# Later first weight splits in the attention stage, and six wide fp32 products in place of 40 filler transposes before the experts

### What does this kernel compute?

```python
def _attn_ref(q, k, v, n_sink, window):          # batch 2, heads 8, seq 768, head_dim 64
    scores = scale * np.matmul(q, k.transpose(0, 1, 3, 2))
    keep = is_sink | in_window                   # 4 sinks, window 128
    scores = np.where(keep, scores, -1000000000.0)
    a = np.exp(scores - np.max(scores, axis=-1, keepdims=True))
    a = a / (np.sum(a, axis=-1, keepdims=True) + 1e-09)
    return np.matmul(a, v)

def _moe_ref(x, w_a, w_b, w_out):                # 1536 tokens, d_model 512, d_ff 1536
    return (x @ w_a) * (x @ w_b) @ w_out

def _moe2_ref(x, w_gate, w1, w2):                # 8 experts, d_ff 1024, cap = 1536 // 8
    logits = x @ w_gate
    ...                                          # highest logits first, until each expert is full
    for e in range(E):
        mask = assigned == e
        h = np.maximum(x[mask] @ w1[e], 0.0)
        out[mask] = h @ w2[e]
```

### Which lines change?

The pieces of the first two weight blocks are split behind duos 10, 15, 20, ... 45 (ScalarE) and 12, 17, ... 47 (GpSimd), counted from zero, where it was 3, 9, ... 45 and 5, 11, ... 47. The fillers before the experts become products of the identity with a tile of `y`, 128x128 by 128x512 in fp32, two where there were 12 transposes and four where there were 28. The 14 transposes at the start and the 15 among the first duos stay.

```diff
-    HIGH_AT = {QT * j + 3: divmod(j, PIECES) for j in range(2 * PIECES)}
-    LOW_AT = {QT * j + 5: divmod(j, PIECES) for j in range(2 * PIECES)}
+    HIGH_AT = {5 * j + 10: divmod(j, PIECES) for j in range(2 * PIECES)}
+    LOW_AT = {5 * j + 12: divmod(j, PIECES) for j in range(2 * PIECES)}
     assert max(LOW_AT) < DUOS
...
+            def keep_clock_up_wide(bank, n):
+
+                pe.wait_ge(y_out, TY * (NY - 1) + 1)
+                for _ in range(n):
+                    pe.matmul(bank[:, :], ident[:, :], y_sb[:, 0, :], start=True, stop=True)
+
...
             pe.wait_ge(idx_ready, 2)
-            keep_clock_up(banks[7], 12)
+            keep_clock_up_wide(banks[7], 2)
             pe.wait_ge(y_stored, 16 * NT)
-            keep_clock_up(banks[7], 28)
+            keep_clock_up_wide(banks[7], 4)
```

### Where does the old version spend its time?

How to read it: one execution, slowest core, us unless ns; L and a number is a source line. 1 busy time by engine, 2 the same in 40 slices (tenths; PEclk the granted TensorE clock), 3 DMA queues, 4 the chain that set the end, 5 groups by cost and what they waited for, 6 DMA issues and landing times.

```text
span 642.9 us, 13224 instructions
## 1 busy us (share of the span) xinstructions
PE 627.3 (98%) x4909; PEld 520.7 (81%) x4909; DVE 312.9 (49%) x1085; ACT 258.2 (40%) x639; POOL 317.0 (49%) x229
## 2 busy tenths in 40 slices
PE   8999999999999999999999999999789999999995
PEld 5666669989899899989977777777688889888894
DVE  5888882111134227725898997888611121112110
ACT  5898893233332332332332224222524442344330
POOL 7656563545455445445456551000087555865561
PEclk9999999999999999999999999999999999999998
DMA  8374232334454463445214151413469656875400
GB/s 275 100 274 149 77 92 67 99 104 124 148 161 122 130 188 109 130 116 183 68 34 148 51 180 34 149 50 126 155 232 361 235 198 219 301 271 195 167 25 24
DMA packets 76094, 94.35 MB, mean 147 GB/s; under 512 B 4448, under 2 KB 53888, under 8 KB 75392
## 3 DMA queue, kind: packets, MB, share of 16 engines
q1 hardware_dynamic: 73696, 86.82, 40.9%
q0 software_dynamic: 2048, 6.29, 3.2%
q10 hardware_dynamic: 288, 0.41, 0.2%
HBM read 87.16 MB, written 6.34 MB: 145 GB/s over the span
## 4 chain that ended last, share of the span: by engine, by line
PE 94%; DVE 2%; DMA 1%; issue 1%; POOL 0%; ACT 0%; POOLq 0%; DVEq 0%
PE bank L1230 15%; PE bank L1112 14%; PE bank L1326 13%; PE bank L1114 13%; PE bank L1113 13%; PE bank L1347 4%; PE bank L1038 4%; PE bank L1099 4%; PE bank L1058 4%; PE bank L1124 2%; PE bank L1273 1%; PE bank L1185 1%; PE bank L1104 1%; PE bank L1052 1%; PE bank L1311 1%; PE bank L1014 1%
## 5 line engine op out<-in xcount | busy, mean ns | idle before, releaser
L500 POOL TENSOR_TENSOR wl_ab<-raw_ab,wh_ab 128x1024 fp32r<-128x1024 f32 x46 | 110.1, 2393 | 117.0 <-ACT wh_ab L607 117.0
L1112 PE MATMUL bank<-xh,wh_ab 128*128 128x384 f32 x384 | 133.0, 346 | 0.0
L1114 PE MATMUL bank<-xh,wl_ab 128*128 128x384 f32 x384 | 128.7, 335 | 0.0
L1113 PE MATMUL bank<-xl,wh_ab 128*128 128x384 f32 x384 | 128.6, 335 | 0.0
L570 POOL TENSOR_TENSOR w2l<-w_raw,w2h 128x1024 fp32r<-128x1024 f32 x32 | 75.1, 2378 | 43.6 <-ACT w2h L721 43.5
L859 DVE TENSOR_TENSOR hid<-hid,bank 128x384 f32<-128x384 f32 x48 | 26.6, 554 | 127.0 <-ACT hid L621 127.0
L1326 PE MATMUL bank<-xgT,w_sb 128*128 128x192 f32 x512 | 86.4, 327 | 0.9 <-DVE xgT L986 0.9
L1326 PEld LDWEIGHTS bank<-xgT,w_sb 128*128 128x128 f32 x512 | 83.3, 190 | 2.0 <-issue 1.0
L621 ACT ACTIVATE hid<-bank 128x384 f32<-128x384 f32 x48 | 23.6, 492 | 150.1 <-PE bank L1114 150.1
L1112 PEld LDWEIGHTS bank<-xh,wh_ab 128*128 128x128 f32 x384 | 72.0, 188 | 8.9 <-issue 8.3
L837 DVE TENSOR_SCALAR_CACHE_REDUCE ge<-lb,L 128x384 bf16<-128x384 f32 (+2 forms) x72 | 72.8, 1011 | 3.3 <-PE bank L1124 3.3
(11 more groups left out here) (143 smaller groups left out, 1016.3 us busy)
## 6 DMA issues: line engine op xcount, KB each, us to landing
w_sb<-in_moe_w_dram SPq DMA_DIRECT2D x8, 2048.0 KB, 8.0
w_raw<-in_moe_w_dram SPq DMA_DIRECT2D x32, 512.0 KB, 6.6
raw_ab<-in_moe_w_a_dram SPq DMA_DIRECT2D x48, 256.0 KB, 2.9
raw_ab<-in_moe_w_b_dram SPq DMA_DIRECT2D x48, 256.0 KB, 3.3
raw_out<-in_moe_w_out_dram SPq DMA_DIRECT2D x24, 256.0 KB, 2.6
lb<-logit_rows SPq DMA_DIRECT2D x4, 1536.0 KB, 6.6
v_sb<-in_v_dram SPq DMA_DIRECT2D x8, 384.0 KB
woT<-in_moe_w_outT_dram SPq DMA_DIRECT2D x1, 3072.0 KB, 10.8
```

The lines of the kernel that those rows point to most:

```text
L500: pool.tensor_tensor(wl_ab[s % 2][:, :], raw_ab[s % 3][:, :], wh_ab[s % 2][:, :].bitcast(F32), ALU.subtract).then_inc(abl_done, 1)
L1112: pe.matmul(dst, lh, rh, start=first, stop=False)
L1113: pe.matmul(dst, lh, rl, start=False, stop=False)
L1114: return pe.matmul(dst, ll, rh, start=False, stop=last)
```

### How fast was the old version?

| what | us |
|---|---|
| median of 3 runs (lowest, highest) | 644.66 (643.49, 645.02) |
| the profiled execution, its own time | 644.6 |
| the profiled execution, its span | 642.9 |
| TensorE busy, of the span | 627.3 (98%) |
| GpSimd, VectorE, ScalarE busy | 317.0, 312.9, 258.2 |
| filler transposes (L1014), count and mid duration of one | 69, 0.273 |
| share of the chain that ended last: TensorE | 94% |

### What was expected?

The prediction took TensorE to set the attention's pace once the pipeline fills, and the store of y and the gather the tail's. 644.66 us - 0.7 (TensorE idle time) + 0.1 (small waits) gave about 644.1 us, range 642.7 to 645.5 us.

### Did it help?

New time over old: 0.9962, so close to no change.

| what | before | after |
|---|---|---|
| median, us (20 runs each) | 644.54 | 641.74 |
| lowest and highest, us | 641.71, 646.48 | 641.08, 642.46 |
| ratio, 95% interval | | 0.9962 [0.9951, 0.9972] |
| span of the profiled execution, us | 642.9 | 639.9 |
| first product of the gated stage starts, us | 97.08 | 96.08 |

The kernel is faster by 0.38%, under the low end of the forecast. The spread counts as much as the median: the single times of before lie over 4.77 us, those of after over 1.38 us. The fastest run of before (641.71 us) is as fast as the median run of after; most of the others carry something more.

A forecast was written before the change was run, and what follows sets the result against it.

The forecast's parts named there:

- Nothing is gained or lost there, as the granted clock was already full.: Tail before the experts: wide products in place of the filler transposes change the time by nothing, the clock being full.
- the fall of the clock: First expert's products, 9.34 us, take up to twice that after wide products; kernel near 647 us; slower by over 0.3%: 0.08.
- The store as a constant: Tail: the chain runs through the store of y and the gather; two wide products, 1.78 us, fit inside the store's wait.
- The fillers' own length: Tail: a 512-column product takes about 0.89 us, so four take 3.56 us and two 1.78 us, off the path.
- 0.7 us in the attention: Attention's start: with the piece moved, ScalarE goes on at about 12.52 instead of 13.2 us, saving 0.7 us of TensorE idle time.
- The wait of 0.94 us: Attention's start: TensorE stands 0.94 us before the values at 14.89 us, for a ScalarE copy behind the piece; 0.7 us goes.
- the denser pieces: Attention: pieces every fifth duo leave ScalarE some 10% of spare time; 0.1 us is charged for small waits.

### Why was the prediction wrong?

**What caused the outcome.** The gain is all in the tail, and has two parts. With only the six wide products changed the kernel took 641.63 us against 644.02 us (ratio 0.9966 [0.9952, 0.9979]); with only the attention's splits moved it took 644.05 us (ratio 1.0003 [0.9985, 1.0021]). The first and larger part is a collision: TensorE's sequencer fetched its next 16 KB of instructions while the last 256 KB of y were being stored. Eight packets of the store came only behind that fetch, and the store, on which the gather waits, took 4.42 us where it needs 2.46 us. What shows it is a kernel with the work of before and nothing but 100 idle wait instructions more on TensorE: fetch 6.35 us earlier, last store 2.46 us, 642.50 us (ratio 0.9977 [0.9960, 0.9995]). Two wide products in place of the 12 transposes, with the 28 kept, do the same: last store 2.45 us, 642.13 us (ratio 0.9976 [0.9959, 0.9994]). How they do it is not shown. The fetch lies among the fillers: it starts when TensorE has begun 8121 to 8137 instructions, in the six kernels whose code was not moved, and the fillers are what comes from the 8117th or 8118th on. That wide products pass these few instructions more slowly, and so put the fetch off, would fit. The second part is the clock: in 22 of 35 runs of the kernel before the mean granted clock was 0.996 or less, and these runs took 1.9 us more on average (644.75 against 642.89 us; in another 23 runs it was 9, and 0.8 us), part of which may be a late store in the same runs. With six wide products it was so in none of 12 runs, and in none of 20 of the changed kernel. The fillers behind the store decide it: with the 100 idle waits and the 28 transposes it was so in 5 of 12 runs, with the same waits and four wide products in none of 12 (641.83 us). By the medians this part is worth 0.5 to 0.9 us: with the first group alone wide the kernel took 642.13 us, with the idle waits alone 642.50 us, with all six products wide 641.63 us.

**"Nothing is gained or lost there, as the granted clock was already full."** This is the step that failed: the fillers' part was put at nothing, and it was worth 2.4 us. In the tail, the granted clock was full in the one execution that had been profiled. The name of the replaced function, and three times spread over 1.5 us, should have asked whether it was full in every run. In the runs where it was not, 28 transposes took 4.94 instead of 3.27 us, or the first expert's 28 products 11.02 instead of 9.34 us. The prediction knew the fall of the clock, but only as a way for the new kernel to be slower, and put it at about 3 us; it was a cost of the old one, and 0.44 and 1.68 us in the two traces that have it. The Trainium skill (TensorE: Matmul & The Clock Gate, section Part 1: The HAM clock gate) says that the clock has just two levels, and that the number of matmuls at the low one after a start differs from run to run of the same kernel. The traces here agree on the levels, with granted clocks of 1.0 and 0.5 alone; by the mean clocks, a fall in mid-kernel too comes in some runs of one kernel and not in others.

**The store as a constant.** The chain in the tail was read rightly: store, gather, transposes, first expert. But the store's 4.42 us were taken as given, and this is where the larger part of the missed gain lay, 1.96 us in the traces. The twelve stores of y in the same trace had a median of 2.5 us from issue to landing; one at 4.42 us on the path was a question, and the row of the instruction packet in the same 4 us was the lead.

**The fillers' own length.** Right: 0.89 us a product was forecast and 0.90 us measured. The fillers were off the path as forecast. What mattered was not how long they take but what TensorE's sequencer does meanwhile, and what clock they leave behind.

**0.7 us in the attention.** The wait of 0.94 us in front of the values went, as forecast. As a term of the sum it is mis-sized: the kernel with that half alone measures no gain. The profile of before was a late run. Five other kernels with the old places started the gated stage at 95.86 to 96.91 us, against 97.08 us there and 96.06 and 96.08 us with the new ones. The wait itself was worth more than 0.7 us, 1.0 us in the traces: the forecast had ScalarE stand until GpSimd's normalisation was done, but in the kernel after it went on at 11.27 us, while that ran from 10.59 to 11.72 us. What ate the gain are the denser pieces, charged at 0.1 us. From the values that had that wait in front (14.89 us before, 13.07 us after) to the gated stage it is 83.0 us in both kernels with the new places, and 82.0 to 82.7 us in the six with the old ones. The gaps are 0.60 us from 20 to 95 us, where the profile of before has none.

**Range and chances.** The measured 641.74 us lie 1.0 us under the range of 642.7 to 645.5 us, and faster by over 0.3% had been given 0.12. The range was built around one effect of 0.7 us, while the tail had two further ones, 2.4 us together at the median, that one trace cannot show as such.

**What stays open.** That the clock's fall behind a wide second group comes from the standing time in front of it, when the store is late, is argued: the profiled run of the kernel with only the second group wide had neither the late store nor the fall. Why the fetch holds the store up in some runs only is open too. The time at which the fetch's record starts does not say: with only the attention's splits moved it was 2.12 us after the issue of the store, which landed late, and with only the six wide products changed 2.14 us, and the store was on time.

### What carries over to other kernels?

When the single times of a kernel spread far more than its rows, read the spread first: look at how the runs part by their mean granted clock before explaining a median, and do not take one profile's clock, or one landing time of a DMA, for that of all runs. Filler work on TensorE is also instructions: it can set when the next instruction fetch comes. Here few wide products did better than many short ones; in general, look for an instruction packet next to any transfer on the path that takes longer than its equals. A gain that comes from where a 16 KB border of code falls will move again with the next edit; the run with idle waits is a cheap test for it.

### What did the runs show of the hardware?

An instruction fetch is not free for others: in two traces the last eight 2 KB packets of a 256 KB store came only behind one 16 KB packet, of 1.70 and 0.93 us by its record, and the store took 4.42 and 4.53 us in place of 2.46 us. The packet's own time is not the whole delay: in the second trace all other packets were through 0.29 us before it started. In six other traces the store took 2.45 or 2.46 us. 100 wait instructions that were satisfied at once, spread over 100 products, made the kernel 1.5 us faster and cost nothing that can be seen. And two fillers that both keep TensorE busy are not alike for the clock: where 28 transposes stood behind the store, the mean clock was 0.996 or less in 4 to 7 of 12 runs, whatever stood in front; with four wide products there, and either two more in front or the code moved, it was so in none of 44, but in 4 of 12 with the 12 transposes in front and the code in its old place.
